# Three banks for up products, and another order for the attention steps beside them

### Which function is being tuned?

```python
# q, k, v, alpha: (4 batches, 8 heads, 768 tokens, 48)
for t in range(S):
    state = alpha[:, :, t, :, None] * state + einsum('bhd,bhe->bhde', k[:, :, t], v[:, :, t])
    y[:, :, t] = einsum('bhd,bhde->bhe', q[:, :, t], state)
x = y.transpose(0, 2, 1, 3).reshape(3072, 384)
# layer 1, w_in (384, 2048), w_out (2048, 384)
h = x @ w_in
x = where(h >= 1, h, where(h <= -1, 0, (h + 1) ** 2 / 4)) @ w_out
# layer 2, weights of the same shapes
h = x @ w_in2
out = (h * clip(h + 3, 0, 6) / 6) @ w_out2
```

### What does the change do?

h_ps gets a third bank, taken from attention, which keeps two; in the opening attention also uses the banks of acc_ps, by turns from pair to pair. The additions of a pair are issued ahead of its transposes, and they no longer share the bank of the queries. The outputs from states of a pair stand among the near scores of the same pair; before, they stood among those of the next pair, and the last pair of a unit had them alone. The four rows of one slot are spread, writes and loads through DRAM change their order, the raw inputs for a later unit are asked for two slots later, and the sums in acc_ps are copied out by ScalarE (finish), not VectorE. Renamed tiles follow. Cut to its core:

```diff
+HBANKS = 3
...
-def block_slots(u):
-    first = 0 if u != -1 else 1
-    return {first: (0, 1), 2: (2,), 3 if u != -1 else 4: (3,), 5: (4, 5, 6, 7), 6: (8,), 8: (9,), 9: (10, 11)}
+def block_slots():
+    return {1: (0, 1), 2: (2,), 4: (3,), 5: (4, 5), 6: (6, 7), 7: (8,), 8: (9, 10), 10: (11,)}
+def place(s):
+    return divmod(s - 1, 3) if 0 < s < 13 else (0, -1)
...
-        h_ps = ctx.enter_context(nc.psum_tensor("h_ps", [P, 2, 512], F32))
+        h_ps = ctx.enter_context(nc.psum_tensor("h_ps", [P, HBANKS, 512], F32))
         acc_ps = ctx.enter_context(nc.psum_tensor("acc_ps", [P, KM, 512], F32))
-        at_ps = ctx.enter_context(nc.psum_tensor("at_ps", [P, 3, 512], F32))
-        q_ps, k_ps, y_ps = at_ps[:, 0, :], at_ps[:, 1, :], at_ps[:, 2, :]
-        add_ps, score_ps = q_ps, k_ps
+        at_ps = ctx.enter_context(nc.psum_tensor("at_ps", [P, 2, 512], F32))
+        def first_bank(n):
+            return acc_ps[:, 0, :] if n in (1, 3) else at_ps[:, 0, :]
+        def second_bank(n):
+            return acc_ps[:, 1, :] if n in (1, 3) else at_ps[:, 1, :]
+        def add_bank(n):
+            return acc_ps[:, 2, :] if n < PAIRS else at_ps[:, 1, :]
...
             def write_q(b):
                 sp.wait_ge(s_qt, 3 * (b + 1))
+                write_rows(bq, d_q, s_qo)
+            def write_k(b):
+                sp.wait_ge(s_kh, 5 * (b + 1))
                 if b:
                     sp.wait_ge(s_tm, 64 * PAIRS * b)
-                write_rows(bq, d_q, s_qo)
-            def write_k(b):
-                sp.wait_ge(s_kh, 5 * (b + 1))
                 write_rows(bk, d_k, s_ko)
...
-                    write_q(b)
                     write_k(b)
                     write_e(b)
-                    load_tm(n)
-                    load_kS(n)
-                    write_S(b)
+                    write_q(b)
                     if b:
                         load_v(n)
+                    load_kS(n)
+                    load_tm(n)
+                    write_S(b)
                     load_S(n)
...
             def to_dims(n):
                 pe.wait_ge(s_tm, 64 * (n + 1))
-                if n:
-                    pe.wait_ge(s_st, CHUNKS * n)
-                    pe.wait_ge(s_keep, 2 * n)
-                for t, dst in ((0, q_ps), (1, k_ps)):
+                if n >= PAIRS:
+                    pe.wait_ge(s_y, 2 * n)
+                    pe.wait_ge(s_st, CHUNKS * (n + 1))
+                elif n >= 2:
+                    pe.wait_ge(s_y, 2 * (n - 1))
+                    pe.wait_ge(s_keep, 2 * (n - 1))
+                if n % PAIRS == 0:
+                    pe.wait_ge(s_DT, n // PAIRS + 1)
+                for t, dst in ((0, first_bank(n)), (1, second_bank(n))):
                     for i in range(TILES):
                         src = tm[0:TOK, t, i].rearrange("p h d -> p (h d)")[:, 0:R]
                         last = nc.tensor.transpose(dst[0:R, i * TOK:(i + 1) * TOK], src, ident[0:TOK, 0:TOK])
...
             def additions(n):
                 a = n // PAIRS
                 pe.wait_ge(s_kS, 32 * (n + 1))
                 pe.wait_ge(s_v[n % 2], 32 * (n // 2 + 1))
-                pe.wait_ge(s_qT, n + 1)
-                pe.wait_ge(s_q24, n + 1)
+                if n >= PAIRS:
+                    pe.wait_ge(s_keep, 2 * n)
+                elif n:
+                    pe.wait_ge(s_st, CHUNKS * n)
                 for c in range(CHUNKS - a % HALVES):
                     for (d0, d1), (t0, t1) in zip(DROWS, TROWS):
-                        last = nc.tensor.matmul(add_ps[d0:d1, c * D:(c + 1) * D], kS[t0:t1, c, :], vv[t0:t1, n % 2, c, :],
+                        last = nc.tensor.matmul(add_bank(n)[d0:d1, c * D:(c + 1) * D], kS[t0:t1, c, :], vv[t0:t1, n % 2, c, :],
                                                 start=True, stop=True, skip_group_check=True)
                 last.then_inc(s_add, 1)
...
-            def products(n, k):
-                additions(n)
+            def products(n):
+                pe.wait_ge(s_kd, n + 1)
                 pe.wait_ge(s_kT, n + 1)
-                pe.wait_ge(s_kd, n + 1)
-                if k:
-                    inter_ready(n - 1)
+                pe.wait_ge(s_qT, n + 1)
+                pe.wait_ge(s_q24, n + 1)
                 for c in range(CHUNKS):
-                    near_scores(n, c)
-                    if k:
-                        inter(n - 1, c)
+                    far_scores(n, c)
+                pe.wait_ge(s_st, CHUNKS * (n + 1))
+                pe.wait_ge(s_q48, n + 1)
                 for c in range(CHUNKS):
-                    last = far_scores(n, c)
+                    inter(n, c)
+                    last = near_scores(n, c)
                 last.then_inc(s_score, 1)
-                if k:
-                    intra(n - 1)
+            def opening(s):
+                k, part = place(s)
+                if s == 0:
+                    to_dims(0)
+                    additions(0)
+                if part == 1:
+                    products(k)
+                if part == 2:
+                    if k + 1 < PAIRS:
+                        to_dims(k + 1)
+                        additions(k + 1)
+                    intra(k)
             def attention(u, s):
                 a, b = u + 1, u + 2
-                n = PAIRS * a + s // 3
-                if unit_ok(a) and s < 12:
-                    if s % 3 == 0:
+                k, part = place(s)
+                n = PAIRS * a + k
+                if a == 0:
+                    opening(s)
+                elif unit_ok(a):
+                    if s == 0:
+                        additions(n)
+                    if part == 0:
                         to_dims(n)
-                    if s % 3 == 1:
-                        products(n, s // 3)
-                if unit_ok(a) and s == 12:
-                    n = PAIRS * a + PAIRS - 1
-                    inter_ready(n)
-                    for c in range(CHUNKS):
-                        inter(n, c)
-                    intra(n)
+                    if part == 1:
+                        products(n)
+                    if part == 2:
+                        intra(n)
+                        if k + 1 < PAIRS:
+                            additions(n + 1)
...
-                if s >= 2:
-                    pe.wait_ge(s_glo, s - 1)
+                if s >= HBANKS:
+                    pe.wait_ge(s_glo, s - HBANKS + 1)
                 for c in range(KM):
                     if f == 0:
                         pe.wait_ge(s_x, u * KM + c + 1)
-                    last = three(h_ps[:, s % 2, 0:U], wi_hi[:, f, c * P:(c + 1) * P], wi_lo[:, f, c * P:(c + 1) * P],
+                    last = three(h_ps[:, s % HBANKS, 0:U], wi_hi[:, f, c * P:(c + 1) * P], wi_lo[:, f, c * P:(c + 1) * P],
...
-                if s == 11:
+                if s == 13:
...
+            def outputs(a, s):
+                k, part = place(s)
+                if unit_ok(a) and part == 2:
+                    values(PAIRS * a + k)
+                    if k:
+                        x_high(a, k - 1)
...
+            def finish(u):
+                if u == 5:
+                    act.wait_ge(s_qo, 32 * UNITS)
+                if u == 6:
+                    act.wait_ge(s_ko, 32 * UNITS)
+                    act.wait_ge(s_kend, UNITS)
+                for c in range(KM):
+                    if c < KM - 1:
+                        act.wait_ge(s_acc, u * (KM - 1) + c + 1)
+                    else:
+                        act.wait_ge(s_g_free, (u + 1) * FS)
+                    if u < UNITS:
+                        dst = x_mid[:, u, c, :]
+                    else:
+                        dst = stage[c][:, :]
+                        if u > UNITS:
+                            act.wait_ge(s_out[c], 16 * (u - UNITS))
+                    copy(dst, acc_ps[:, c, 0:U]).then_inc(s_acc_free, 1)
...
-                n = PAIRS * a + s // 3
-                if unit_ok(a) and s < 12 and s % 3 == 0:
-                    levels(n)
-                if unit_ok(a) and s < 12 and s % 3 == 1:
-                    states(n)
-                    keep(n)
+                k, part = place(s)
+                n = PAIRS * a + k
+                if a == 0:
+                    if s == 0:
+                        levels(0)
+                        states(0)
+                    if part == 1:
+                        keep(k)
+                    if part == 2 and k + 1 < PAIRS:
+                        levels(k + 1)
+                        states(k + 1)
+                elif unit_ok(a):
+                    if s == 0:
+                        states(n)
+                    if part == 0:
+                        levels(n)
+                    if part == 1:
+                        keep(n)
+                    if part == 2 and k + 1 < PAIRS:
+                        states(n + 1)
                 if unit_ok(b):
-                    for i in block_slots(u).get(s, ()):
+                    for i in block_slots().get(s, ()):
```

(100 more changed lines are left out.)

17 lines of the change are left out of this document (8 added, 9 removed).

### Where does the old version spend its time?

The page is one execution under the profiler, slowest core; times in us unless marked ns, Lnnn a source line. Parts: engine busy times, 40 slices in busy tenths (PEclk is TensorE's granted clock), DMA queues, the critical chain, the costliest instruction groups (busy, mean ns, idle before and its releaser), DMA issues.

```text
span 1072.1 us, 24088 instructions
## 1 busy us (share of the span) xinstructions
PE 950.6 (89%) x9864; PEld 926.6 (86%) x9864; DVE 608.0 (57%) x1223; ACT 419.0 (39%) x801; POOL 247.0 (23%) x296
## 2 busy tenths in 40 slices
PE   0025788999999999999999999999999999999998
PEld 0024687989989989899899999999999999999998
DVE  5638568687685895868855466533433343434343
ACT  1101434535444454454454554333333333333332
POOL 5233532242322432324220143210101010101000
PEclk9999899999999999999999999999999999999999
DMA  8573761824527338354252224000000000000000
GB/s 191 139 139 59 170 116 35 187 56 118 106 57 162 60 82 156 60 133 88 48 125 58 58 67 125 1 1 24 23 1 23 1 23 1 23 1 23 1 23 23
DMA packets 164910, 74.62 MB, mean 70 GB/s; under 512 B 132864, under 2 KB 150976, under 8 KB 164800
## 3 DMA queue, kind: packets, MB, share of 16 engines
q1 hardware_dynamic: 154576, 57.15, 23.9%
q10 hardware_dynamic: 10224, 15.93, 6.6%
HBM read 51.12 MB, written 20.74 MB: 67 GB/s over the span
## 4 chain that ended last, share of the span: by engine, by line
PE 57%; DVE 3%; issue 1%; ACT 1%; ACTq 0%; DVEq 0%
PE acc_ps L481 9%; PE h_ps L481 9%; PE h_ps L483 9%; PE acc_ps L483 9%; PE h_ps L482 9%; PE acc_ps L482 9%; PE at_ps L442 1%; DVE prod L682 1%; PE at_ps L400 1%; PE at_ps L431 1%; DVE sS L686 1%; PE at_ps L412 0%; ACT g L623 0%; PE at_ps L383 0%; ACT g L626 0%
## 5 line engine op out<-in xcount | busy, mean ns | idle before, releaser
L790 DVE SCALAR_TENSOR_TENSOR h_ps<-g,h_ps 128x384 f32<-128x384 f32 x256 | 143.5, 560 | 274.5 <-ACT g L628 169.1
L543 ACT ACTIVATE g_hi<-h_ps 128x384 fp32r<-128x384 f32 x256 | 125.5, 490 | 133.5 <-DVE h_ps L790 133.0
L481 PE MATMUL h_ps<-x_hi,wa_hi 128*128 128x384 f32 x384 | 132.2, 344 | 20.3 <-DVE g_lo L796 20.2
L628 ACT ACTIVATE g<-h_ps,half_bias 128x384 f32<-128x384 f32 x128 | 74.5, 582 | 179.6 <-PE h_ps L483 179.6
L481 PE MATMUL acc_ps<-g_hi,wb_hi 128*128 128x384 f32 x384 | 136.0, 354 | 1.0 <-DVE x_mid L819 1.0
L623 ACT ACTIVATE g<-h_ps,half_bias 128x384 f32<-128x384 f32 x128 | 74.3, 581 | 148.5 <-PE h_ps L483 135.4
L483 PE MATMUL h_ps<-x_hi,wa_lo 128*128 128x384 f32 x384 | 130.4, 340 | 0.0
L482 PE MATMUL h_ps<-x_lo,wa_hi 128*128 128x384 f32 x384 | 130.3, 339 | 0.0
L483 PE MATMUL acc_ps<-g_hi,wb_lo 128*128 128x384 f32 x384 | 129.5, 337 | 0.8 <-issue 0.8
L482 PE MATMUL acc_ps<-g_lo,wb_hi 128*128 128x384 f32 x384 | 129.1, 336 | 0.0
L481 PE MATMUL acc_ps<-wa_hi,g_hi 128*128 128x384 f32 x384 | 128.7, 335 | 0.0
(11 more groups left out here) (105 smaller groups left out, 1705.8 us busy)
## 6 DMA issues: line engine op xcount, KB each, us to landing
pT<-d_p SPq DMA_DIRECT2D x32, 168.0 KB, 2.8
x_mid<-in_q ACTq DMA_DIRECT2D x32, 144.0 KB, 4.5
d_q<-x_mid SPq DMA_DIRECT2D x16, 288.0 KB, 2.5
d_k<-x_mid SPq DMA_DIRECT2D x16, 288.0 KB, 3.6
d_e<-prod SPq DMA_DIRECT2D x16, 288.0 KB, 3.3
tm<-d_q SPq DMA_DIRECT2D x64, 72.0 KB, 2.6
tm<-d_k SPq DMA_DIRECT2D x64, 72.0 KB, 2.6
kS<-d_e SPq DMA_DIRECT2D x64, 72.0 KB, 3.1
```

The lines of the kernel that those rows point to most:

```text
L481: nc.tensor.matmul(out_ap, hi_l, hi_r, start=start, stop=False, skip_group_check=True)
L543: return nc.scalar.activation(dst, src, ACT.Copy, **kw)
L628: nc.scalar.activation(g[:, s % 2, :], h_ps[:, s % 2, 0:U], ACT.Relu, bias=half_bias[:, 1:2], scale=1.0).then_inc(s_sq, 1)
L790: nc.vector.scalar_tensor_tensor(full, g[:, s % 2, :], ops[0], full, ops[1], ops[2]).then_inc(s_g, 1)
```

### How fast was the old version?

| | before |
|---|---|
| median of 3 runs | 1073.57 us (1073.18 to 1077.78) |
| the profiled execution: time, span | 1073.86 us, 1072.1 us |
| TensorE (PE) busy | 950.6 us, 89% of the span |
| weight loads (PEld) busy | 926.6 us, 86% |
| VectorE (DVE) busy | 608.0 us, 57% |
| ScalarE (ACT) busy | 419.0 us, 39% |
| GpSimd (POOL) busy | 247.0 us, 23% |
| mean granted clock of TensorE | 0.993 |

### Faster or slower?

New time over old: 1.0162, so slower.

The changed kernel takes 1091.89 us (median of 4 runs, 1091.09 to 1093.59) against 1074.03 us before: a ratio of 1.0162 with a 95% interval of 1.0134 to 1.0189, slower by 17.9 us. The forecast was 1047 us.

What follows compares the result with a forecast made beforehand. A chain of transfers, VectorE steps and short matmuls sets the pace in the first 115 us, then TensorE's idle time and work. Gains of 15 + 7 + 5 = 27 us take 1073.6 to about 1047 us, range 1034 to 1061.

Steps and rivals of the forecast that it cites:

- a pure gain of 15 us: Up products: a third bank cuts their 20.2 us of waits for low parts, helped by thinner VectorE row slots; 15 us.
- nothing lost or gained: Copies of the sums moved to ScalarE: they fit beside its work, 39% of the span, at no cost or gain.
- Outputs from states for free: 7 us: Last pair of each of eight units: 1.36 us of lone outputs vanish when interleaved with scores; about 7 us after overlap.
- The opening: 5 us: First 115 us: separate banks and two rows for four remove part of the additions' 10.8 us waits for VectorE; 5 us.
- they stay: Opening: the 51.3 us of waits for the first tokens' transfers remain, because the loads keep their place behind the same traffic.
- The forecast's way to a slower kernel: Later raw loads and queries' write delay second unit's rows; opening grows 15 to 25 us, about 1080 us; chance slower 0.07.

### Why was the prediction wrong?

**The main cause: the third up bank was paid for with a new wait, and the wait was not priced.** To give up products three banks, attention went from three to two outside the opening, and the additions of a pair now lie in the bank that its transposes write. So the transposes must wait until VectorE has read the last addition, at the end of eight chained states (2.3 us, behind a join and whatever rows stand ahead). In the changed kernel they waited 17.3 us in 11 waits. Giving the bank back, and nothing else, brought 1091.89 us down to 1081.05 us, 10.8 of the 17.9 us lost; with the copies and the requests also put out of ScalarE's way, the same exchange was worth 7.2 us (1086.09 against 1078.88 us). These are prices of the exchange as a whole. When the bank alone was given back, 17.3 us of waits for states went and 16.9 us of waits for low parts came, 8.2 of them in the first unit behind ScalarE's requests; how the 10.8 us divide among the other waits that shrank was not tried.

**The step that failed** was to take the third bank as a pure gain of 15 us. The diff shows the price in one line, a wait of the transposes for the states of their own pair, and the forecast passed over it. The mechanism on the other side was right: before, up products waited 20.2 us for low parts, and after the change they did not wait for them at all; one down product waited 3.8 us. But 9.7 of the 20.2 us lay in the first unit, which still became 3.0 us longer. In a full unit of the kernel before (215 to 290 us) there was little to gain:

```profile
PE h_ps L481 <- DVE g_lo L796: 2.1, 2, 1.7
```

That is smaller than the price. With two banks, and copies and requests out of ScalarE's way, the up products of one unit waited 1.36, 0.80 and 0.39 us for low parts, 2.6 us in all; with three banks and the rest alike, the transposes and the outputs within a chunk waited 0.87, 0.21, 0.38 and 2.06 us, 3.5 us in all, and the granted clock of the unit was 0.98, not 1.00. TensorE was busy 68.3 us in it instead of 67.3, and the unit took 71.8 instead of 70.0 us. (The 1.36 and the 0.87 us stand behind rows that came late because the requests had been moved to SyncE; they are on both sides.)

**Copies on ScalarE: "nothing lost or gained".** Wrong, and by a similar slip: ScalarE is busy 40% of the span, but what counts is what stands ahead in its queue at the end of a unit. At the end of one unit the copies came behind four requests that took 1.75 us together, and down products waited 10.0 us in five waits; the next gate, and with it the first states of the unit, slipped too. With the copies alone back on VectorE the kernel took 1087.35 us, roughly 4.5 less; with copies and requests both out of the way and three banks kept, 1086.09 us, 5.8 less. With two banks the two together are worth only 2.2 us (1081.05 to 1078.88 us), and there the intervals of the two kernels overlap. Both values are probably too low, because SyncE, to which the requests were moved, asked for the raw inputs later and made the rows of the first unit late. That the prices don't add up fits bank and queue delaying one chain; this was not shown.

**Outputs from states for free: 7 us.** The mechanism holds, but the size was read in the wrong stage. The 1.36 us of a last pair's lone outputs came from the opening, where the same 28 matmuls take longer than later. In a full unit of layer 1 of the kernel before:

```profile
403.83 0.83 PE L431 MATMUL at_ps<-q,St 48*48 48x48 f32 x28
404.82 0.92 PE L442 MATMUL at_ps<-pT,vv 48*48 48x48 f32 x32 [0.16 <-PE at_ps L431]
```

From 403.83 to 404.82 the lone outputs took 0.99 us. But a pair's scores with another pair's outputs among them took 1.12 us from their start to the next matmul (381.76 to 382.88), and in the new order, with far scores first and the pair's own outputs among its near scores, 1.28 us (369.04 to 370.32). The first pair of a unit, whose scores stood alone before, took 1.21 us (354.05 to 355.26). So scores and outputs of four pairs took 1.21 + 3 x 1.12 + 0.99 = 5.56 us before and 4 x 1.28 = 5.12 us after, an estimate from these rows: 0.4 us per unit are left of the 1.36 that were counted. TensorE's busy time per unit moved from 66.66 and 66.96 us to 66.63 and 66.75.

**The opening: 5 us.** None came. The waits of additions for VectorE's products (10.8 us) are gone, but within the opening the waits for the first tokens rose from 46.8 to 57.1 us, 10.3 more, and the first up product starts 0.5 us later than before. So the forecast's "they stay" failed too: the time freed on TensorE was spent waiting for transfers. The forecast itself warned that VectorE still has all of its rows to do before the last pair ends; its sum counted the gain all the same. What sets the end of the opening was not tried.

**The forecast's way to a slower kernel**, later raw loads that stretch the opening by 15 to 25 us, is not what happened: the opening kept its length. The later requests stood in ScalarE's queue ahead of the first gate of layer 1 instead: VectorE joined that gate at 127.94 us, before at 123.12.

**What stays open.** With the bank trade and the copies undone and the requests moved to SyncE, the kernel still took 3.6 us more than before, while two of its full units took 70.0 us each, about as before. This is no clean price of the rest of the change. In its first unit VectorE stood idle for 9.73 us until the queries and keys had come that SyncE asked for from 131.63 us on (ScalarE in the changed kernel from 122.70), and an up product waited 8.72 us. With the bank alone undone, the requests still ahead of ScalarE's gates, an up product waited 8.23 us in that unit. To ask for the inputs where the kernel before did, two slots earlier on ScalarE, was not tried, and neither were the row slots and the order of the writes by themselves.

### What carries over to other kernels?

A bank given to one stage is taken from another: before counting the gain, list which two results now share a bank, and ask how long the second writer waits for the last reader of the first, on the engine that reads it and with everything that stands ahead there. An engine's busy share doesn't say whether a moved copy is free; look at what its queue holds in the slot where the copy lands, requests for transfers among it. The same holds for an experiment: requests moved off one queue stood behind other work on the next, and made a third engine wait 9 us in one unit. And take the cost of a step from the stage where it will be saved: the same 28 matmuls took 1.36 us in one stage and 0.83 us in another.

### What did the runs show of the hardware that was not expected?

A row product of VectorE with both inputs in SBUF took 2.69 us in place of 0.95 while GpSimd ran two multiplications and a subtraction of 1.0 us each. Timeline of the kernel after:

```profile
394.42 1.02 POOL L957 TENSOR_TENSOR x_mid<-x_mid,ba 128x384 f32<-128x384 f32 x1
395.39 1.00 POOL L960 TENSOR_TENSOR x_mid<-x_mid,ba 128x384 f32<-128x384 f32 x1
395.47 2.69 DVE L745 TENSOR_TENSOR prod<-x_mid 128x768 f32<-128x768 f32 x1 [0.64 <-POOL x_mid L957]
396.35 1.00 POOL L997 TENSOR_TENSOR x_lo<-x_mid,x_hi 128x384 fp32r<-128x384 f32 x1
```

Products of this shape had a mean of 1004 ns before and of 1318 ns after, because the new slots put one of them beside GpSimd's work. The 1.7 us lost here stand in the chain of VectorE steps, without a pause of 0.2 us in it, that leads to the states of the unit's last pair, so they are part of its 2.15 us wait. The Trainium skill, "SBUF — State Buffer", section "Who interferes with whom", says that a VectorE instruction with two SBUF inputs contends with a GpSimd instruction that reads SBUF; the trace agrees.

TensorE's granted clock fell behind some of the short waits. Granted clock of TensorE in one stretch of layer 1 of the kernel after (before, 1.00 in the same stretch):

```profile
200.00:250.00 50.00, 47.08 (x590) 45.08 (x589) 31.80 (x72) 23.01 (x48) 17.76 (x21) 0.93 0.53 100
```

In it a down product waited 2.92 us for copies, until 212.99 us; from 212 to 216 us the granted clock was 0.53, close to the lower of the two levels, 1.2 of 2.4 GHz. Not every short wait did this. With three banks and ScalarE's queue free, the clock was 0.79 in the 8 us around each of the five waits of about 2.1 us of a unit's last transposes, the first of them being

```profile
255.00:263.00 8.00, 5.85 (x29) 5.56 (x29) 7.57 (x22) 4.22 (x9) 2.26 (x2) 0.79 0.01 2
```

In the changed kernel it was 0.79 around two of the five such waits (259 to 267 and 550 to 558 us) and 1.00 around the others (406 to 414 us, for one). TensorE's busy time rose by 5.5 us, at the same 9864 matmuls; the mean granted clock fell from 0.993 to 0.987, and 0.6% of 956 us is 5.7 us, an estimate that fits.
